# Another order of queries in a chunk, remainders in four instructions, and another order of ScalarE's and VectorE's work

## The diff under test

- The queries of a chunk stand by token modulo 16, then by token // 16. The access patterns of the query matmuls, of the copies to `A` and the masks follow; the host turns the output back in another order.
- `fill_lo` is four instructions on a quarter of the columns each.
- VectorE does `gate_lo` of place 5 (`TOP`) behind the raise of the level, not in front of it.
- ScalarE does `fill_hi` ahead of its other work of a place; those of places 4 and 5 come in place 6. `gate_hi` of place 6 moves into place 5, between the two `take_turned`. `bonus(s + 1, 1)` comes behind `hidden_read`.

```diff
+ROW = 16
+NROW = C // ROW
+NPIECE = 4
...
             def fill_lo(n):
                 pool.wait_ge(s_whi, n + 1)
-                nc.gpsimd.tensor_tensor(slice_part(n, 1), slice_raw(n), slice_part(n, 0).bitcast(fp32),
-                                        ALU.subtract).then_inc(s_wlo, 1)
+                size = (WS1 if n < NF1 else WS2) // NPIECE
+                for j in range(NPIECE):
+                    part = slice(j * size, (j + 1) * size)
+                    last = nc.gpsimd.tensor_tensor(slice_part(n, 1)[:, part], slice_raw(n)[:, part],
+                                                   slice_part(n, 0)[:, part].bitcast(fp32), ALU.subtract)
+                last.then_inc(s_wlo, 1)
...
-                            queries = AP(rkwd, HP * h * WID + r_at + at + 1, [[WID, D], [e_at - r_at - 1, 2], [2, HALF]])
+                            queries = AP(rkwd, HP * h * WID + e_at + at,
+                                         [[WID, D], [2, ROW // 2], [r_at + 1 - e_at, 2], [ROW, NROW]])
...
-                            queries = AP(rkwd, HP * h * WID + at + L + 1, [[WID, D], [-1, 2], [2 * L, HALF // L], [2, L // 2]])
+                            queries = AP(rkwd, HP * h * WID + at + L,
+                                         [[WID, D], [2 * L, ROW // 2 // L], [1, L], [ROW, NROW]] if L < ROW else
+                                         [[WID, D], [2 * L, HALF // L], [1, L]])
...
-                                                state, AP(rkwd, HP * h * WID + r_at + m * C + 1, [[WID, D], [-1, 2], [2, HALF]]),
+                                                state, AP(rkwd, HP * h * WID + r_at + m * C, [[WID, D], [1, ROW], [ROW, NROW]]),
...
-                m, n = L // 2, C // L
-                out = AP(A[x], m, [[2 * NT * C, P], [NT * C, 2], [C, NT], [L, n], [1, m]])
+                m, n = NROW * L, ROW // 2 // L
+                out = AP(A[x], m, [[2 * NT * C, P], [NT * C, 2], [C, NT], [2 * m, n], [1, m]])
...
-                if n:
+                if n and i != TOP:
                     gate_lo(n - 1)
...
                 elif i <= TOP:
                     for x in range(2):
                         raise_level(s, x, i)
+                    if n and i == TOP:
+                        gate_lo(n - 1)
...
+            def fills_at(s, i):
+                m = NPLACE * s + i - 6
+                if i in (TOP - 1, TOP):
+                    return ()
+                return range(max(m - 2 if i == TOP + 1 else m, 0), min(m + 1, NF1))
...
-                if n:
+                if n and i != TOP + 1:
                     gate_hi(n - 1)
+                for m in fills_at(s, i):
+                    fill_hi(m)
...
                 elif i == 7 and s + 1 < NSTEP:
                     bonus(s + 1, 0)
-                    if s:
-                        bonus(s + 1, 1)
...
                 if i == TOP:
-                    for x in range(2):
-                        take_turned(s, x)
+                    take_turned(s, 0)
+                    if n is not None:
+                        gate_hi(n)
+                    take_turned(s, 1)
                 elif i == 7:
+                    if s and s + 1 < NSTEP:
+                        bonus(s + 1, 1)
                     for x in range(2):
                         take_y(s, x)
...
-                m = NPLACE * s + i - 6
-                if m == 2:
-                    fill_hi(2)
-                    fill_hi(3)
-                elif 0 <= m < NF1 and m != 3:
-                    fill_hi(m)
```

More of the change, by code:

```diff
@@ L687, in take_high @@
                         r = slice(g * C + j * HALF, g * C + j * HALF + 16)
-                        at = (g * C + j * HALF) * 2 * NT * C + 16 * j + 8
-                        dst = AP(A[x], at, [[2 * NT * C, 16], [NT * C, 2], [C, NT], [HALF, 2], [1, 8]])
-                        src = AP(att_ps[x], (g * C + j * HALF) * 1024 + 8 * j, [[1024, 16], [512, 2], [HALF, NT], [16, 2], [1, 8]])
+                        at = (g * C + j * HALF) * 2 * NT * C + 2 * j + 1
+                        dst = AP(A[x], at, [[2 * NT * C, ROW], [NT * C, 2], [C, NT], [NROW, ROW]])
+                        src = AP(att_ps[x], (g * C + j * HALF) * 1024 + ROW * j, [[1024, ROW], [512, 2], [HALF, NT], [1, ROW]])
                         last = nc.scalar.activation(dst, src, ACT.Copy)
@@ L697, in take_top @@
                     r = slice(g * C, g * C + HALF)
-                    dst = AP(A[x], g * C * 2 * NT * C + 16, [[2 * NT * C, HALF], [NT * C, 2], [C, NT], [HALF, 2], [1, 16]])
-                    src = AP(att_ps[x], g * C * 1024, [[1024, HALF], [512, 2], [HALF, NT], [16, 2], [1, 16]])
+                    dst = AP(A[x], g * C * 2 * NT * C + 2, [[2 * NT * C, HALF], [NT * C, 2], [C, NT], [1, 2], [NROW, ROW]])
+                    src = AP(att_ps[x], g * C * 1024, [[1024, HALF], [512, 2], [HALF, NT], [ROW, 2], [1, ROW]])
                     last = nc.scalar.activation(dst, src, ACT.Copy)
@@ L853 @@
     uu = np.ascontiguousarray(uu.reshape(P, NPAIR)[:, order])
-    s, i = np.arange(P)[:, None] % C, np.arange(HALF)[None, :]
-    mask = np.stack([(s // L == 2 * (i % 16 // (L // 2))) for L in LEVELS[1:-1]], 1).astype(np.int32)
-    first = np.concatenate([s // 2 == i, s == 2 * i], 1).astype(np.int32)
+    s, pos = np.arange(P)[:, None] % C, np.arange(C)[None, :]
+    t = pos // NROW + ROW * (pos % NROW)
+    first = ((s == t) | ((t % 2 == 1) & (s == t - 1))).astype(np.int32)
+    mask = []
+    for L in LEVELS[1:-1]:
+        q = t[:, t[0] // L % 2 == 1]
+        mask.append((s // L == q // L - 1).astype(np.int32))
+    mask = np.ascontiguousarray(np.stack(mask, 1))
     ident = np.eye(P, dtype=f4)
@@ L884 @@
     got = res.results[0]["out"]
-    order = np.concatenate([np.arange(HALF) + HALF, np.arange(HALF)]).reshape(2, HALF).T.reshape(-1)
+    order = np.arange(C).reshape(ROW, NROW).T.reshape(-1)
     return np.ascontiguousarray(got.transpose(2, 1, 0).reshape(TOK // C, C, DM)[:, order].reshape(TOK, DM))
```

## What the kernel has to compute

```python
for t in range(S):                                 # per batch and head
    cur = einsum('bhd,bhe->bhde', u * kt, vt)
    y[:, :, t] = einsum('bhd,bhde->bhe', rt, state + cur)
    state = wt[..., None] * state + einsum('bhd,bhe->bhde', kt, vt)
x = y as 3072 x 384
h = x @ w_in;  x = (h * clip(h + 3, 0, 6) / 6) @ w_out      # 2048 hidden
x = ((x @ w_a) * (x @ w_b)) @ w_out2                        # 1536 hidden
```

## The kernel as it stood

| | before |
|---|---|
| median of 3 runs | 1020.28 us (1019.7 to 1023.29) |
| the profiled execution | 1021.68 us, span 1019.8 us, granted clock 0.986 of full |
| TensorE matmuls busy | 985.3 us, 97% |
| VectorE busy | 461.1 us, 45% |
| ScalarE busy | 359.9 us, 35% |
| GpSimd busy | 120.9 us, 12% |
| TensorE busy in 0 to 60 us | 39.06 us, clock 0.83 |
| in 60 to 115 us | 50.27 of 55 us, clock 0.94 |
| in 115 to 165 us | 47.10 of 50 us, clock 1.00 |
| in 265 to 415 us | 150.00 of 150 us, clock 1.00 |

### Its profile

One profiled execution on the slowest core, in us unless ns is written; L12 is line 12 of the kernel. 1 busy time (PEld: TensorE's weight loads), 2 busy tenths in 40 slices (PEclk: granted clock), 3 DMA queues, 4 the chain that ended last, 5 costly groups with the idle time before them and its releaser, 6 DMA issues.

```text
span 1019.8 us, 24524 instructions
## 1 busy us (share of the span) xinstructions
PE 985.3 (97%) x10904; PEld 848.8 (83%) x10904; DVE 461.1 (45%) x795; ACT 359.9 (35%) x658; POOL 120.9 (12%) x129
## 2 busy tenths in 40 slices
PE   5789899999999999999999999999999999999998
PEld 4688789888888888888999988888888888888886
DVE  6677777877677644333435322222222232222221
ACT  1545535354443524333435422222221222221222
POOL 2345330201202002000004420000000000000000
PEclk9689999999999999999999999999999999999999
DMA  6463222323121010000004200000000000000000
GB/s 209 133 203 101 67 83 81 86 58 93 55 80 46 27 54 1 1 1 1 1 2 138 93 1 1 31 1 1 31 1 1 31 0 1 31 1 1 31 1 31
DMA packets 17543, 46.16 MB, mean 45 GB/s; under 512 B 2336, under 2 KB 3360, under 8 KB 17440
## 3 DMA queue, kind: packets, MB, share of 16 engines
q1 hardware_dynamic: 17152, 44.21, 13.7%
q10 hardware_dynamic: 288, 0.40, 0.1%
HBM read 38.70 MB, written 4.72 MB: 43 GB/s over the span
## 4 chain that ended last, share of the span: by engine, by line
PE 87%; DVE 5%; issue 3%; ACT 2%; POOL 2%; DMA 0%; ACTq 0%; DVEq 0%; POOLq 0%
PE h_ps L477 47%; PE acc_ps L493 32%; PE att_ps L394 4%; DVE rkwd L567 1%; POOL rkwd L348 1%; PE att_ps L404 1%; DVE rkwd L584 1%; PE att_ps L379 1%; ACT rkwd L677 1%; DVE X L594 1%; DVE A L553 1%; DMA rkwd<-rkw_in 0%; PE att_ps L444 0%; PE att_ps L428 0%; ACT G L761 0%
## 5 line engine op out<-in xcount | busy, mean ns | idle before, releaser
L477 PE MATMUL h_ps<-XH,W_rest 128*128 128x512 f32 x720 | 231.3, 389 | 0.0
L493 PE MATMUL acc_ps<-G,W 128*128 128x384 f32 (+1 forms) x1008 | 218.7, 361 | 0.0
L477 PE MATMUL h_ps<-XH,W 128*128 128x384 f32 (+1 forms) x672 | 210.2, 372 | 0.0
L616 DVE TENSOR_TENSOR G<-act,G 128x512 fp32r<-128x512 f32 (+1 forms) x184 | 130.5, 709 | 167.6 <-ACT G L761 167.4
L493 PEld LDWEIGHTS acc_ps<-G,W 128*128 128x128 f32 x1008 | 182.3, 189 | 17.3
L761 ACT ACTIVATE G<-act 128x512 fp32r<-128x512 f32 (+1 forms) x184 | 109.4, 594 | 195.0 <-PE acc_ps L493 95.1
L611 DVE TENSOR_TENSOR act<-act,h_ps 128x512 f32<-128x512 f32 x72 | 49.5, 688 | 282.1 <-ACT act L750 282.1
L477 PEld LDWEIGHTS h_ps<-XH,W_rest 128*128 128x128 f32 x720 | 135.1, 188 | 28.1
L750 ACT ACTIVATE act<-h_ps 128x512 f32<-128x512 f32 x72 | 43.1, 598 | 278.0 <-PE h_ps L477 278.0
L477 PE MATMUL h_ps<-X_lo,W_rest 128*128 128x512 f32 x360 | 140.0, 389 | 0.0
L477 PEld LDWEIGHTS h_ps<-XH,W 128*128 128x128 f32 x672 | 126.2, 191 | 14.1
(11 more groups left out here) (51 smaller groups left out, 639.5 us busy)
## 6 DMA issues: line engine op xcount, KB each, us to landing
rkwd<-rkw_in SPq DMA_DIRECT2D x47, 384.0 KB, 3.3
rkwd<-v_in SPq DMA_DIRECT2D x16, 384.0 KB, 3.1
W_raw<-w_in SPq DMA_DIRECT2D x16, 384.0 KB, 4.7
W_rest_raw<-w_in SPq DMA_DIRECT2D x10, 576.0 KB, 3.7
out<-X SPq DMA_DIRECT2D x18, 256.0 KB, 2.2
X<-Y SPq DMA_DIRECT2D x16, 72.0 KB, 2.6
W_first_raw<-w_in SPq DMA_DIRECT2D x2, 576.0 KB, 4.2
rkwd<-rkw_in ACTq DMA_DIRECT2D x1, 384.0 KB, 4.9
```

The source lines that it names most:

```text
L477: last = nc.tensor.matmul(h_ps[i][:, 0:w], weights(second, f, wp, half * DM + k * P), X_lo[:, k, STARTS[t]:STARTS[t] + w] if xp else XH[:, ...
L493: last = nc.tensor.matmul(acc_ps[:, k, 0:w], weights(second, f, wp, at + k * P), G[buffer(n)][:, gp, 0:w], start=(f == 0 and p == 0), stop ...
L616: nc.vector.tensor_tensor(g[:, 1, 0:w], act_sb[buffer(n)][:, 0:w], g[:, 0, 0:w].bitcast(fp32), ALU.subtract).then_inc(s_glo, 1)
```

## Forecast, written ahead of the run

TensorE was taken as busy nearly without a break from about 115 us, with chains between engines bounding before. 1020.3 - 3.5 - 2 + 3 + 3 was written as about 1020.5, lowered to 1019.5 us for overlapping waits; range 1011 to 1034.

## On the chip

Slower: a run takes 2.2% more time than it did.

| | before | after |
|---|---|---|
| median of 4 runs each | 1020.95 us | 1043.69 us (1042.12 to 1044.78) |
| ratio, 95% interval | | 1.0222 (1.0200 to 1.0244) |
| span of the profiled execution | 1019.8 us | 1040.2 us |
| TensorE busy | 985.3 us | 1000.7 us |
| ScalarE busy | 359.9 us | 384.0 us |

The kernel became 2.2% slower, with as many matmuls. Of the 20.4 us of span, 15.4 are TensorE busy for longer (1000.7 - 985.3), the rest idle.

The account below looks back on a forecast made before the run.

Parts of the forecast that it names:

- the start: Start, step 1: decays begin some 2 us earlier, remainders in pieces return about 1.5 us; 3.5 us gained.
- the transposes: Place 5: the transposes' 0.71 us wait for VectorE's raise of level 5 shrinks; about 2 us back over seven steps.
- the gate's rounding: Between ScalarE's two copies of turned keys: delays the updates' second half 0.8 us in seven steps; 3 us added.
- the new order of queries: Attention matmuls reading queries in steps of 16 elements: 1.3 ns per 32 columns would be 6 us; 3 us added.
- The strongest way to slower: Wide step costs a quarter of the time of 3776 matmuls (66 us), ending at 1036 us; slower overall 0.31.
- the copies of scores to `A`: VectorE's copies with longer runs lie off the path; no time counted, and ScalarE's copies to `A` not mentioned.
- The absorption: Later idle time absorbs half of the updates' 0.8 us wait in seven steps, leaving 3 us added.

## Afterwards

### Why the prediction was wrong

It forecast 1019.5 us, no change, as a sum of gains and losses of a few us each: 3.5 us gained at the start and 2 in the transposes, 3 us lost to the gate's rounding and 3 to the new order of queries. (These terms make 1020.8, not the 1020.5 written; it changes nothing.) The kernel took 1043.69 us, outside its range of 1011 to 1034.

**The main cause.** The new order of the queries costs 33.1 us: with the new order of work and the old order of queries the kernel takes 1010.58 us, and 1043.69 with both new. It costs this in two places, half each. TensorE's matmuls that read 64 queries (the first scores of each token with itself and its neighbour, and the reads of the carried state) do so in steps of 64 bytes, where they read in steps of 8: with these reads alone as before the kernel took 1026.35 us, 17.3 less. ScalarE's copies of levels 4 and 5 write to `A` in steps of 16 bytes, where they wrote runs, and the transposes wait for them: with these copies alone in runs it took 1026.51 us, 17.2 less. With both as before it took 1008.88 us, so nothing else of the order of queries shows.

**The step that failed first: the reads, put at 3 us, cost 17.3.** The prediction took the price of a wide step from the matmuls of level 1 (queries in steps of 16 bytes) against level 2 (in pairs), 1.3 ns for 32 columns, and doubled it for 64; of the 6 us that came out it put in 3, without a reason. But a level matmul takes its time mostly by the keys loaded: before, 96 of them took 1.45 us with 60 columns of keys and 1.03 with 32, both with 32 queries in steps of 8 bytes. A slower read mostly hides there. Level 1, which already read in steps of 16 bytes, took 1.59 us before and 1.57 after for 96 matmuls; levels 2 and 3 went from 1.45 and 1.37 to 1.55 and 1.57, so levels 1 to 3 of one step grew by only 0.28 us in 288 matmuls. With 64 queries it doesn't hide: a matmul's own time went from 217 to 288 ns, 96 first scores from 1.57 to 2.87 us (13.5 ns each), 80 state reads from 1.54 to 2.81 us (15.9 ns each). The price of one shape was carried to another that has another limit. The strongest way to slower that the prediction named, a quarter of 66 us or 16.5, has this mechanism. That its size comes near 17.3 us is luck: it put 4.4 ns on each of 3776 matmuls, and the runs show 13.5 to 15.9 ns on 1472 of them and 1 ns (0.28 us / 288) on the others.

**What was not in the sum at all: ScalarE's copies, 17.2 us.** The prediction put the copies of scores to `A` at nothing because VectorE's have longer runs and lie off the path. That is right of VectorE's: they fell from 868 to 576 ns and gained nothing that shows. ScalarE's copies of levels 4 and 5 had their outputs changed the other way, from runs of 8 and 16 elements to single elements 16 bytes apart: 321 to 508 ns and 478 to 846. They are on the path in step 0, where they delay the first scores of step 1 by 2.1 us, and in place 5 of the later steps, where the transposes need their banks: 3.05 us instead of 1.23 in step 6. They also delay what ScalarE does behind them, for which TensorE waits 1.8 us in three places. Together with the waits of the transposes from 60 to 400 us, 8.7 us, that is 12.6 of the 17.2 us; the rest is open. The gain of 2 us that was forecast for the transposes, which waited 0.71 us in step 1, didn't come for this reason: with the old order of queries and the new order of work they wait 0.1 us in all from 110 to 420 us, where they waited 1.1, but in the kernel after they wait 0.76 and 0.85 us in step 1, for ScalarE.

**The gate's rounding between the copies of turned keys: right, and undersized.** Forecast was a wait of the updates of some 0.8 us in seven steps, half of it absorbed by later idle time, 3 us. The updates wait 0.53 to 0.63 us in each, and in step 6 0.84 us more passes in that block; with the old place of the rounding the kernel took 1037.69 us, 6.0 less, about seven times 0.84. The absorption was the error. Before, TensorE waited 3.3 us in seven places in front of first scores, from 60 to 400 us; after, it waits in front of none there, with the rounding in either place, so that idle time was no longer there to take the new wait up.

**The gains at the start: right in kind, too small.** Forecast were 3.5 us at the start and 2 in place 5. With the old order of queries the new order of work, with the remainders in pieces, makes the kernel 1020.41 - 1010.58 = 9.8 us faster, although it contains the loss of 6.0 (the updates wait 4.0 us in seven steps there as well), so the gains are worth about 15.8 us if that loss is the same there (an estimate, not run). Of this, 7.9 us are there when the first scores of step 2 start (83.89 instead of 91.79 us), 13.6 at those of step 3 (126.93 instead of 140.48). GpSimd's remainder of slice 1 is done before the decays of step 1 can begin, and these start at 41.48 us there instead of 45.31. VectorE's instructions take less time: the remainders of the gate took 1008 ns on average from 43 to 141 us before and 673 there. The Trainium skill says in "SBUF — State Buffer", section "SBUF: two separate sides", that a VectorE instruction with two inputs in SBUF and a GpSimd instruction that reads SBUF compete for a port pair, which the first to start holds for its whole instruction. One raise, with both inputs in SBUF, took 2.48 us beside a whole remainder before and 1.27 beside the quarters after, which agrees with it in kind. The pieces have a price on GpSimd: from 43 to 141 us a remainder took 1.92 us whole, and its four quarters 4 x 0.76 us with the old order of queries. Which share of the gain the four pieces have and which the new order of the copies stays open; no run took one alone.

### What to carry to other kernels

Before an order of columns is changed, follow it through every access pattern that reads or writes it, engine by engine, and price each by a row of the same shape: here VectorE's copies got faster off the path, while TensorE's reads and ScalarE's writes got slower on it. The old layout, with neighbours 8 bytes apart for the matmuls with 64 moving columns and runs for ScalarE's outputs, keeps the gain of 1% that the order of work brings here. A change made of several parts should be timed in parts, since here a gain of 10 us hid under a loss of 33.

### What the runs showed of the hardware

- A matmul that reads its 64 moving columns of 4 bytes in steps of 8 bytes takes as long as with columns side by side (222 and 217 ns); at 16, 32 and 64 bytes it takes 293, 294 and 288 ns, whatever the length of the runs. The Trainium skill says in "SBUF — State Buffer", section "Door 1: The DMA port swizzle (why `[64,N]` ≈ `[32,N]`)", that SBUF has lines of 16 bytes, that at least two accesses to a line are needed for full bandwidth, and that each crossing to a new line costs. The flat price from 16 bytes on, and none at 8, agree with it.
- ScalarE's copies pay for a wide step of the output too: 192 elements of a row took 321 ns in runs, 349 ns at 8 bytes, 434 at 12 and 508 at 16; 384 elements took 478, 511 and 846 to 855 ns. At 16 bytes that is 0.96 to 0.97 ns more per element (187 / 192 and 368 / 384).
- Waits of TensorE can be followed by a lower clock, but need not be: after a stretch of the kernel after in which it ran 2.35 of 4 us, the granted clock showed 0.72 and 0.85 in the next two stretches of 4 us, partly the lower of its two levels, and a projection took 2.84 us instead of 1.73. With the rounding put back it ran 2.71 and 2.75 of 4 us in two such stretches running (208 to 216 us), and the clock stayed at 1.00.
